# A dense layer's output product: plain 32-bit operands, one matmul in place of three of rounded parts

## The chip, the core and the metric

The kernel runs on one core of a Trainium2 chip. Its engines work side by side: TensorE (PE: matmuls; PEld: the loading of their stationary operand), VectorE (DVE), ScalarE (ACT), GpSimd (POOL) and SyncE (SP), which here only issues transfers. The metric is the device time of one execution in microseconds (us).

## The reference, cut

Attention, a layer of eight experts of which each token uses two, and a dense layer, all in 32-bit floats. 2304 tokens (4 x 576), width 512. The change touches the dense layer alone:

```python
def _moe2_ref(x, w_in, w_out):          # x (2304, 512), w_in (512, 2048), w_out (2048, 512)
    h = x @ w_in
    relu6 = np.clip(h + 3.0, 0.0, 6.0)
    g = h * relu6 / 6.0
    return (g @ w_out).astype(np.float32)
```

## The kernel before

A 32-bit matrix product is mostly made of three matmuls of rounded parts. Each operand is split into a high part, which is the number rounded to the type `float32r`, and a low part, which is the rest, in that type too; then high x high, high x low and low x high are added in the same place of PSUM (the function `three`, lines 1066 to 1072). Two products are not made so: in the attention, `v_gates` (L1113) and `outputs` (L1164) are matmuls of plain 32-bit operands, as is each transposition (L1227, L1284). `outputs` makes 1 + 2 + 3 + 4 + 5 = 15 products for each of 32 heads.

The dense layer runs over 6 tiles of 384 tokens (`T2`), and in each over 16 chunks `f` of 128 of the 2048 hidden units. For a chunk, TensorE multiplies `w_in` with the tile's transposed rows `x2t` (4 parts of the width x 3 matmuls of 384 columns) into one of banks 3 to 6. ScalarE makes `tt` from that (L752), VectorE makes `gg` from `tt` and the bank (L1041), ScalarE copies `gg` to its high part `gt[..][0]` (L755), and VectorE subtracts for the low part `gt[..][1]` (L1044). TensorE then takes the chunk into the output, in `down`: 3 groups of 128 tokens, each with three matmuls of 512 columns, added up over the 16 chunks in banks 0 to 2. TensorE's order is the input product of chunk f, then `down` of chunk f - 1. While a tile runs, the next tile's rows are gathered by GpSimd (`gather_routed`, L621), combined by VectorE (L1015, L1017) and transposed by TensorE (L1284).

Weights come in units of 512 KB (128 partitions x 1024 numbers). SP loads a unit into one of four places of `stage` (L397, in `load_w`), ScalarE rounds it to the high part (L697, `weights_hi`) and VectorE subtracts (L976, `weights_lo`), both into `wa` or `wb`. A unit's load waits until the unit three before it has been split. Experts use `wa` and `wb` in turn; the last expert's weights are in `wb`. `w_in` goes to `wa` while the last expert runs, `w_out` to `wb` after it: four units (`HEAD_UNITS`) are split ahead of the dense layer, four within its first tile.

Each engine has its own list of instructions, written out by hand and run in order; semaphores hold them together. Between the last expert tile and the dense layer the order is: the expert's output rows are moved out of PSUM to `ybuf` by ScalarE (L716) and VectorE (L995), stored to `y_slots` from ScalarE's queue (L722), and gathered back by GpSimd for the first three groups of tokens (L621); VectorE combines them, TensorE transposes, ScalarE and VectorE split the result into `x2t`, and the dense layer begins. At the end of each tile SP stores the output (L492).

Of the kernel before, what the change touches and what calls it, by code (L numbers as in the profile page):

```python
# [5 lines left out]
P = 128  # L6
F32 = mybir.dt.float32
F32R = mybir.dt.float32r
BF16 = mybir.dt.bfloat16
I32 = mybir.dt.int32  # L10
ACT = mybir.ActivationFunctionType
ALU = mybir.AluOpType
# [3 lines left out]
def build_attention_moe(nc, q_t, k_t, v, v_t, w_gates, noise, w1, w2, w_in, w_out, out):  # L16

    BH, DH, S = q_t.shape
    N, D = out.shape
# [45 lines left out]
    T2 = S2 * P  # L65
    NM = N // P
    NT2 = NM // S2
    F2C = F2 // P

    WU = 1024  # L70
    STG = 4
    WPE = 2 * DC
    HEAD_UNITS = 4
    assert WPE == FC
    assert DC * F == 4 * WU and FC * D == 4 * WU and DC * F2 == 8 * WU and F2C * D == 8 * WU
    assert USES % 3 == 0
# [1 line left out]
    with ExitStack() as ctx:  # L78
        def sb(c, name, shape, dt):
            return c.enter_context(nc.sbuf_tensor(name, shape, dt))  # L80

        def sem(name):
            return ctx.enter_context(nc.semaphore(name))
# [7 lines left out]
        bank = ctx.enter_context(nc.psum_tensor("bank", [P, 8, 512], F32))  # L91
# [54 lines left out]
        inv.close()  # L146


        moe = ExitStack()
        wb = sb(moe, "wb", [P, 16 * WU], F32R)  # L150
        inner = ExitStack()
# [11 lines left out]
        x2t = [[sb(moe, f"x2t{i}{w}", [P, DC, T2], F32R) for w in "hl"] for i in range(2)]  # L163
        tt = sb(moe, "tt", [P, T2], F32)
        gg = [sb(moe, f"gg{i}", [P, T2], F32) for i in range(2)]
        gt = [[sb(moe, f"gt{i}{w}", [P, T2], F32R) for w in "hl"] for i in range(2)]
        obuf = sb(moe, "obuf", [P, S2, D], F32)
        moe.close()

# [6 lines left out]
        def weight(slot, row, c0, width_):  # L176

            at = row + c0
            return [x[:, at % WU:at % WU + width_] for x in unit_at(slot, at // WU)]
# [7 lines left out]
        def w_in_at(c, f):  # L187
            return weight(0, c * F2, f * P, P)

        def w_out_at(f):  # L190
            return weight(1, f * D, 0, D)


        ident_made = sem("ident_made")
# [49 lines left out]
        w_split = sem("w_split")  # L244
# [6 lines left out]
        y_act = sem("y_act")  # L251
# [10 lines left out]
        h2_ready = sem("h2_ready")  # L262
        relu_ready = sem("relu_ready")
        g_ready = sem("g_ready")
        g_hi = sem("g_hi")
        g_lo = sem("g_lo")
        o2_ready = sem("o2_ready")
        o2_act = sem("o2_act")
        o2_dve = sem("o2_dve")
# [56 lines left out]
        def mlp_src(u):  # L326
            if u < 8:
                return w_in[(u // 2) * P:(u // 2 + 1) * P, (u % 2) * WU:(u % 2 + 1) * WU]
            return w_out[(u - 8) * 2 * P:(u - 7) * 2 * P, :].rearrange("(c p) n -> p c n", p=P)
# [4 lines left out]
        def _(sp):  # L334
# [54 lines left out]
            def load_w(n, src):  # L389

                num, ring, first = n
                if not first:
                    wait_reg(w_split, num - (STG - 1))
                dst = stage[:, ring, :]
                if len(src.shape) == 3:
                    dst = dst.rearrange("p (c n) -> p c n", c=src.shape[1])
                sp.dma_start(dst, src).then_inc(w_loaded[ring], 16)  # L397
# [27 lines left out]
            for h in range(2, BH):  # L425
# [12 lines left out]
                if h >= 8 and h % 3 == 2 and STG + (h - 8) // 3 < WPE:  # L438
                    u = STG + (h - 8) // 3
# [31 lines left out]
            def load_expert(e, last):  # L471
                lo, hi = tile_bounds(sp, e)
                zero_tile(e)
                with sp.Fori(lo, hi) as t:
                    for u in range(WPE):
                        load_w((WPE * t + WPE + u, u % STG, False), mlp_src(u) if last else w_src(e + 1, u))
                return hi

            with sp.Fori(0, E - 1) as e:
                load_expert(e, False)  # L480
            total = load_expert(E - 1, True)
            for u in range(WPE):
                load_w((WPE * total + WPE + u, u % STG, False), mlp_src(WPE + u))


            out_v = out.rearrange("(p m) d -> p m d", m=NM)
            with sp.Fori(0, NT2 // 2) as i2:
                for par in range(2):
                    i = 2 * i2 + par
# [141 lines left out]
        def _(act):  # L631
            a = nc.scalar
# [61 lines left out]
            def weights_hi(slot, u, t):  # L694

                act.wait_ge(w_loaded[u % STG], 16 * (2 * t + 3 + u // STG))
                a.activation(unit_at(slot, u)[0], stage[:, u % STG, :], ACT.Copy).then_inc(w_hi, 1)  # L697
# [31 lines left out]
                        expert_tile(t, par)  # L729

            _, total = tile_bounds(act, E - 1)
            for u in range(HEAD_UNITS):
                weights_hi(1, u, total)

            def x2_unit_hi(tile, par, j):
                act.wait_ge(x2_ready, S2 * tile + j + 1)
                a.activation(x2t[par][0][:, :, j * P:(j + 1) * P], bank[:, 7, :], ACT.Copy).then_inc(x2_hi, 1)
# [10 lines left out]
            def mlp_tile(i, par, first=False, last=False):  # L748
                for f in range(F2C):
                    act.wait_ge(h2_ready, F2C * i + f + 1)  # L750

                    a.activation(tt[:], bank[:, 3 + f % 4, 0:T2], ACT.Relu, bias=0.5, scale=1.0 / 6.0  # L752
                                 ).then_inc(relu_ready, 1)
                    act.wait_ge(g_ready, F2C * i + f + 1)
                    a.activation(gt[f % 2][0][:], gg[f % 2][:], ACT.Copy).then_inc(g_hi, 1)  # L755
                    if first and f % 2 == 0 and f // 2 + HEAD_UNITS < WPE:
                        weights_hi(1, f // 2 + HEAD_UNITS, total)
                    if f == 0 and not first:
                        rows_out(i - 1)
                    if f in (6, 10, 14) and not last:  # L760
                        x2_unit_hi(i + 1, 1 - par, (f - 6) // 4)
# [10 lines left out]
        def _(dve):  # L772
            d = nc.vector
# [198 lines left out]
            def weights_lo(slot, u, t):  # L972

                dve.wait_ge(w_hi, WPE * t + WPE + u + 1)
                hi, lo = unit_at(slot, u)
                d.tensor_tensor(lo, stage[:, u % STG, :], hi.bitcast(F32), ALU.subtract).then_inc(w_split, 1)  # L976
# [23 lines left out]
                    with dve.Fori(lo, hi) as t:  # L1000
                        expert_tile(t, par)
            _, total = tile_bounds(dve, E - 1)
            for u in range(HEAD_UNITS):
                weights_lo(1, u, total)

            wtok = route_tok[:].bitcast(F32)

            def combine(tile, par, j):
# [29 lines left out]
            def mlp_tile(i, par, first=False, last=False):  # L1038
                for f in range(F2C):
                    dve.wait_ge(relu_ready, F2C * i + f + 1)  # L1040
                    d.scalar_tensor_tensor(out=gg[f % 2][:], in0=tt[:], scalar=1.0, in1=bank[:, 3 + f % 4, 0:T2],  # L1041
                                           op0=ALU.min, op1=ALU.mult).then_inc(g_ready, 1)
                    dve.wait_ge(g_hi, F2C * i + f + 1)
                    d.tensor_tensor(gt[f % 2][1][:], gg[f % 2][:], gt[f % 2][0][:].bitcast(F32), ALU.subtract  # L1044
                                    ).then_inc(g_lo, 1)
                    if first and f % 2 == 0 and f // 2 + HEAD_UNITS < WPE:
                        weights_lo(1, f // 2 + HEAD_UNITS, total)
                    if f == 0 and not first:
                        rows_out(i - 1)
                    if f in (3, 7, 11) and not last:  # L1050
                        combine(i + 1, 1 - par, (f - 3) // 4)
                    if f in (6, 10, 14) and not last:
                        x2_unit_lo(i + 1, 1 - par, (f - 6) // 4)
# [10 lines left out]
        def _(pe):  # L1064
            t_ = nc.tensor

            def three(dst, sides, start, stop):

                (ah, al), (bh, bl) = sides
                t_.matmul(dst, ah, bh, start=start, stop=False)  # L1070
                t_.matmul(dst, ah, bl, start=False, stop=False)  # L1071
                return t_.matmul(dst, al, bh, start=False, stop=stop)  # L1072
# [217 lines left out]

            def down(i, f, first):

                pe.wait_ge(g_lo, F2C * i + f + 1)
                if first:
                    pe.wait_ge(w_split, WPE * total + WPE + f // 2 + 1)
                for j in range(S2):
                    last = three(bank[:, j, :], ([x[:, j * P:(j + 1) * P] for x in gt[f % 2]],
                                                 w_out_at(f)), f == 0, f == F2C - 1)
                    if f == F2C - 1:
                        last.then_inc(o2_ready, 1)  # L1300

            def mlp_tile(i, par, first=False, last=False):
                pe.wait_ge(x2_lo, S2 * i + S2)
                for f in range(F2C):
                    if not first or f >= 4:
                        pe.wait_ge(g_lo, F2C * i + f - 3)
                    if first and f == 0:
                        pe.wait_ge(w_split, WPE * total + WPE)
                    for c in range(DC):
                        product = three(bank[:, 3 + f % 4, 0:T2],  # L1310
                                        (w_in_at(c, f), [x[:, c, :] for x in x2t[par]]), c == 0, c == DC - 1)
                    product.then_inc(h2_ready, 1)

                    if f >= 1:
                        if f == 1 and not first:
                            pe.wait_ge(o2_act, 2 * i)
                            pe.wait_ge(o2_dve, i)
                        down(i, f - 1, first)
                    elif not first:
                        down(i - 1, F2C - 1, False)  # L1320
                    if f in (5, 9, 13) and not last:
                        x2_unit(i + 1, 1 - par, (f - 5) // 4)
# [38 lines left out]
```

## Time and profile before

| | |
|---|---|
| time, median of 3 runs | 1236.88 us (1235.88 to 1237.64) |
| the profiled execution's own time | 1238.39 us |
| its span, from the first instruction to the last | 1236.7 us |
| TensorE busy | 1135.5 us, 92% of the span |
| VectorE, ScalarE, GpSimd busy | 493.3, 407.1, 220.3 us |
| dense layer, first matmul to the end of the span | 820.3 to 1236.7 us |

An engine's busy time is the time in which at least one of its instructions runs. A matmul's record is longer than its share of the engine, since matmuls overlap in the array; the cost of one in a run of them is the step from its start to the next one's. Granted clock 1.00 is the full level of TensorE's clock, 2.4 GHz, and 0.50 is the lower, 1.2 GHz.

### The profile page before, as it was taken

To read this page: it belongs to the slowest core of one execution; us is meant where nothing else is said; L and a number is where in the kernel's file an instruction comes from. 1 tells how busy PE (TensorE), PEld (TensorE's weight loads), DVE (VectorE), ACT (ScalarE), POOL (GpSimd) and SP (SyncE) were. 2 spreads that over 40 slices of the span, in tenths; PEclk is the share of its full clock that TensorE was granted. 3 is DMA by queue.
4 is the path that set the end of the run, shared out by engine and by line. 5 is a ranking of instruction groups with operands and counts; after the bars stand their busy time and mean duration, and the time that the engine had idled before them with its cause. 6 is when DMAs were issued, how large, how long until landed. Compare 5 with 4: busy or idle time off the path is not lost.

```text
span 1236.7 us, 17946 instructions
## 1 busy us (share of the span) xinstructions
PE 1135.5 (92%) x6649; PEld 1040.7 (84%) x6650; DVE 493.3 (40%) x907; ACT 407.1 (33%) x755; POOL 220.3 (18%) x198
## 2 busy tenths in 40 slices
PE   2999999933899999999999999759999999999998
PEld 2999999933798888989898989659999999999997
DVE  7445545463334343333433333434333333333322
ACT  2555555410223232333323332323322222222222
POOL 5546555103101010101010110131010010100000
PEclk9999999975799999999999999969999999999999
DMA  8678878301534343435253533241011111100000
GB/s 225 134 169 207 181 172 181 79 20 43 195 124 153 112 153 127 150 113 177 92 189 108 172 111 110 108 156 34 33 33 31 43 35 42 27 32 0 26 1 26
DMA packets 80842, 127.48 MB, mean 103 GB/s; under 512 B 30786, under 2 KB 40082, under 8 KB 80792
## 3 DMA queue, kind: packets, MB, share of 16 engines
q1 hardware_dynamic: 71720, 95.06, 26.9%
q0 software_dynamic: 6768, 21.26, 5.8%
q10 hardware_dynamic: 2304, 10.49, 2.1%
q8 instruction: 32, 0.52, 0.2%
q14 instruction: 18, 0.15, 0.0%
HBM read 86.94 MB, written 30.49 MB: 95 GB/s over the span
## 4 chain that ended last, share of the span: by engine, by line
PE 90%; DVE 5%; DMA 3%; issue 1%; ACT 1%; POOL 1%; POOLq 0%; SPq 0%; ACTq 0%; DVEq 0%
PE bank L1072 23%; PE bank L1071 23%; PE bank L1070 23%; PE bank L1164 9%; PE bank L1101 3%; PE bank L1148 2%; PE bank L1147 2%; PE bank L1113 2%; PE bank L1227 1%; PE bank L1284 1%; PE bank L1127 1%; DMA xg<-x_rows,idx 1%; DMA gb<-y_slots,route_tok 1%; DMA v_aug<-in_v 1%; DVE xtl L966 1%
## 5 line engine op out<-in xcount | busy, mean ns | idle before, releaser
L1041 DVE SCALAR_TENSOR_TENSOR gg<-tt,bank 128x384 f32<-128x384 f32 x96 | 53.2, 554 | 208.1 <-ACT tt L752 208.1
L1164 PE MATMUL bank<-v_aug,ex 128*128 128x128 f32 x960 | 130.4, 279 | 1.3 <-DMA v_aug<-in_v 1.3
L1164 PEld LDWEIGHTS bank<-v_aug,ex 128*128 128x128 f32 x960 | 123.1, 193 | 3.9 <-DMA v_aug<-in_v 1.5
L829 DVE TENSOR_REDUCE negmax<-bank 128x1 fp32r<-128x576 f32 (+4 forms) x160 | 83.5, 541 | 105.5 <-PE bank L1101 105.4
L752 ACT ACTIVATE tt<-bank 128x384 f32<-128x384 f32 x96 | 47.2, 491 | 236.0 <-PE bank L1072 236.0
L660 ACT ACTIVATE ex<-bank 128x448 f32<-128x448 f32 (+2 forms) x128 | 60.9, 502 | 82.1 <-PE bank L1148 82.1
L985 DVE SCALAR_TENSOR_TENSOR ht0l<-bank,ht0h 128x320 fp32r<-128x320 f32 x64 | 30.8, 491 | 140.2 <-ACT ht0h L705 140.2
L1070 PE MATMUL bank<-xth,wa 128*128 128x320 f32 x256 | 80.6, 315 | 1.5 <-DVE xtl L966 1.5
L1071 PE MATMUL bank<-xtl,wa 128*128 128x320 f32 x256 | 80.2, 313 | 0.0
L1072 PE MATMUL bank<-xth,wa 128*128 128x320 f32 x256 | 80.2, 313 | 0.0
L1070 PE MATMUL bank<-xth,wb 128*128 128x320 f32 x256 | 79.2, 309 | 0.0
L1071 PE MATMUL bank<-xtl,wb 128*128 128x320 f32 x256 | 79.1, 309 | 0.0
L1072 PE MATMUL bank<-xth,wb 128*128 128x320 f32 x256 | 79.1, 309 | 0.0
L1101 PE MATMUL bank<-k_aux,q_aux 96*128 96x288 f32 (+2 forms) x192 | 60.6, 372 | 18.8 <-DVE k_aux L786 9.4
L705 ACT ACTIVATE ht0h<-bank 128x320 fp32r<-128x320 f32 x64 | 27.2, 437 | 153.2 <-PE bank L1072 153.2
L985 DVE SCALAR_TENSOR_TENSOR ht1l<-bank,ht1h 128x320 fp32r<-128x320 f32 x64 | 31.4, 491 | 108.5 <-ACT ht1h L705 108.5
L705 ACT ACTIVATE ht1h<-bank 128x320 fp32r<-128x320 f32 x64 | 28.0, 438 | 135.1 <-PE bank L1072 135.0
L598 POOL DMA_DIRECT2D idx<-slot_token x9 | 5.3, 594 | 371.0 <-DVE xtl L966 353.7
L621 POOL DMA_INDIRECT ga<-y_slots,route_tok x18 | 18.0, 1001 | 296.0 <-DVE x L1017 238.3
L1070 PE MATMUL bank<-x2t0h,wa 128*128 128x384 f32 x192 | 66.8, 348 | 1.5 <-DVE x2t0l L1023 1.5
L1072 PE MATMUL bank<-x2t0h,wa 128*128 128x384 f32 x192 | 65.9, 343 | 0.0
L1071 PE MATMUL bank<-x2t0l,wa 128*128 128x384 f32 x192 | 65.7, 342 | 0.0
(194 smaller groups left out, 2918.9 us busy)
## 6 DMA issues: line engine op xcount, KB each, us to landing
stage<-in_moe_w SPq DMA_DIRECT2D x64, 512.0 KB, 3.3
y_slots<-zeros SPq DMA_DIRECT2D x40, 256.0 KB, 2.3
k_raw<-in_k_t SPq DMA_DIRECT2D x30, 288.0 KB, 5.4
y_slots<-ybuf ACTq DMA_DIRECT2D x8, 768.0 KB, 3.3
v_tr<-in_v_t SPq DMA_DIRECT2D x16, 288.0 KB, 5.2
out<-obuf SPq DMA_DIRECT2D x6, 768.0 KB, 3.3
q_raw<-in_q_t SPq DMA_DIRECT2D x15, 288.0 KB, 4.0
k_aux<-k_hl SPq DMA_DIRECT2D x30, 144.0 KB, 2.7
```

Of the source, the lines that this page charges most:

```text
L660: a.activation(ex[h % 2][:, lo:hi], st_view(h, n, lo, hi), ACT.Exp, scale=SCALE).then_inc(exp_done, 1)
L705: a.activation(ht[f % 2][0][:, i * HALF:(i + 1) * HALF], bank[:, 5 + (SUB + n) % 3, 0:HALF], ACT.Relu).then_inc(h_hi, 1)
L752: a.activation(tt[:], bank[:, 3 + f % 4, 0:T2], ACT.Relu, bias=0.5, scale=1.0 / 6.0).then_inc(relu_ready, 1)
L829: d.reduce_max(negmax[h % 2][:, at[0], at[1]:at[1] + 1], max_view(t), AX.X, negate=True).then_inc(max_done, 1)
L985: d.scalar_tensor_tensor(out=at[1], in0=bank[:, 5 + (SUB + n) % 3, 0:HALF], scalar=0.0, in1=at[0].bitcast(F32), op0=ALU.max, op1=ALU.subtr ...
L1041: d.scalar_tensor_tensor(out=gg[f % 2][:], in0=tt[:], scalar=1.0, in1=bank[:, 3 + f % 4, 0:T2], op0=ALU.min, op1=ALU.mult).then_inc(g_read ...
L1070: t_.matmul(dst, ah, bh, start=start, stop=False)
L1071: t_.matmul(dst, ah, bl, start=False, stop=False)
L1072: return t_.matmul(dst, al, bh, start=False, stop=stop)
L1101: last = t_.matmul(view[:, c0:c1], q_aux[0:MROW, r, t * P:(t + 1) * P], k_aux[0:MROW, r, c0:c1], start=True, stop=True)
L1113: last = t_.matmul(flat[:, VG_AT + t * 2 * G2:VG_AT + t * 2 * G2 + WN], v_tr[pair % 2][:, t * P:(t + 1) * P], gates[:, pair % DC, :], star ...
L1164: last = t_.matmul(bank[:, O_BANK + i, t * ON:t * ON + WN], ex[h % 2][:, at:at + P], v_all[pair % 2][:, v_at:v_at + WN], start=c == 0, sto ...
```

## The change

`down` multiplies `gg` itself with `w_out` itself, both plain 32-bit numbers, in one matmul call in place of three. `gt` and its two instructions for each chunk go, and so do the split of `w_out` and its way through `stage`. `w_out` has a tile of its own, `w_out_sb`, of 32 KB for each partition, which lies where the first half of `wb` lies. Its eight loads are issued by SP in a row, once ScalarE has moved out the last expert tile's rows. The first tile's `down` waits for the load of its unit.

```diff
-    HEAD_UNITS = 4
...
+        whole = ExitStack()
+        w_out_sb = sb(whole, "w_out_sb", [P, 2 * WPE, D], F32)
+        whole.close()
         moe = ExitStack()
         wb = sb(moe, "wb", [P, 16 * WU], F32R)
...
-        gt = [[sb(moe, f"gt{i}{w}", [P, T2], F32R) for w in "hl"] for i in range(2)]
...
-        def w_out_at(f):
-            return weight(1, f * D, 0, D)
...
-        g_hi = sem("g_hi")
-        g_lo = sem("g_lo")
+        w_out_loaded = [sem(f"w_out_loaded{u}") for u in range(WPE)]
...
             total = load_expert(E - 1, True)
+            wait_reg(y_act, 3 * total)
             for u in range(WPE):
-                load_w((WPE * total + WPE + u, u % STG, False), mlp_src(WPE + u))
+                sp.dma_start(w_out_sb[:, 2 * u:2 * u + 2, :], mlp_src(WPE + u)).then_inc(w_out_loaded[u], 16)
...
-            for u in range(HEAD_UNITS):
-                weights_hi(1, u, total)
...
                     act.wait_ge(g_ready, F2C * i + f + 1)
-                    a.activation(gt[f % 2][0][:], gg[f % 2][:], ACT.Copy).then_inc(g_hi, 1)
-                    if first and f % 2 == 0 and f // 2 + HEAD_UNITS < WPE:
-                        weights_hi(1, f // 2 + HEAD_UNITS, total)
...
-            for u in range(HEAD_UNITS):
-                weights_lo(1, u, total)
...
-                    dve.wait_ge(g_hi, F2C * i + f + 1)
-                    d.tensor_tensor(gt[f % 2][1][:], gg[f % 2][:], gt[f % 2][0][:].bitcast(F32), ALU.subtract
-                                    ).then_inc(g_lo, 1)
-                    if first and f % 2 == 0 and f // 2 + HEAD_UNITS < WPE:
-                        weights_lo(1, f // 2 + HEAD_UNITS, total)
...
             def down(i, f, first):
-                pe.wait_ge(g_lo, F2C * i + f + 1)
+                pe.wait_ge(g_ready, F2C * i + f + 1)
                 if first:
-                    pe.wait_ge(w_split, WPE * total + WPE + f // 2 + 1)
+                    pe.wait_ge(w_out_loaded[f // 2], 16)
                 for j in range(S2):
-                    last = three(bank[:, j, :], ([x[:, j * P:(j + 1) * P] for x in gt[f % 2]],
-                                                 w_out_at(f)), f == 0, f == F2C - 1)
+                    last = t_.matmul(bank[:, j, :], gg[f % 2][:, j * P:(j + 1) * P], w_out_sb[:, f, :],
+                                     start=f == 0, stop=f == F2C - 1)
...
                     if not first or f >= 4:
-                        pe.wait_ge(g_lo, F2C * i + f - 3)
+                        pe.wait_ge(g_ready, F2C * i + f - 3)
```

## Rows read from the trace of the kernel before

**Rows 1.** The page: busy time of TensorE; the group of L1164's matmuls.
```profile
PE 1135.5 (92%) x6649; PEld 1040.7 (84%) x6650; DVE 493.3 (40%) x907; ACT 407.1 (33%) x755; POOL 220.3 (18%) x198
...
L1164 PE MATMUL bank<-v_aug,ex 128*128 128x128 f32 x960 | 130.4, 279 | 1.3 <-DMA v_aug<-in_v 1.3
```
**Rows 2.** Stretches: length, busy us (count) by engine, granted clock, DMA share, GB/s.
```profile
core 0: us, PE busy (x) PEld busy (x) DVE busy (x) ACT busy (x) POOL busy (x), PEclk, DMA share, GB/s
...
800.00:830.00 30.00, 13.04 (x49) 11.48 (x50) 13.65 (x18) 7.53 (x11) 13.37 (x12) 0.56 0.54 175
...
822.00:824.00 2.00, 2.00 (x8) 2.00 (x8) 0.00 (x0) 0.00 (x0) 0.00 (x0) 0.50 0.10 39
...
826.00:1232.00 406.00, 405.77 (x2060) 366.91 (x2058) 141.19 (x246) 113.63 (x221) 22.67 (x24) 1.00 0.08 26
```
**Rows 3.** Timeline of TensorE in the dense layer: start, duration, line, shapes.
```profile
932.24 0.34 PE L1071 MATMUL bank<-x2t1l,wa 128*128 128x384 f32 x1
...
933.97 0.33 PE L1072 MATMUL bank<-x2t1h,wa 128*128 128x384 f32 x1
934.15 0.39 PE L1070 MATMUL bank<-wb,gt1h 128*128 128x512 f32 x1
...
936.00 0.39 PE L1072 MATMUL bank<-wb,gt1l 128*128 128x512 f32 x1
```
**Rows 4.** Timeline of TensorE in the attention, around two runs of matmuls.
```profile
102.08 0.22 PE L1147 MATMUL bank<-q_lh,k_hl 128*128 128x128 f32 x1
102.14 0.28 PE L1148 MATMUL bank<-q_aux,k_aux 97*128 97x128 f32 x1
...
104.75 0.41 PE L1164 MATMUL bank<-v_aug,ex 128*128 128x128 f32 x2
...
104.75 1.30 PE L1164 MATMUL bank<-v_aug,ex 128*128 128x128 f32 x10
105.80 0.51 PE L1101 MATMUL bank<-k_aux,q_aux 96*128 96x288 f32 x2
```
**Rows 5.** The chain that ended last, in the gap: start, length, what.
```profile
796.22 3.14 DMA y_slots<-ybuf
...
800.24 1.76 POOL ga L621
...
802.30 7.72 DMA gb<-y_slots,route_tok
...
820.28 0.69 PE bank L1070
820.97 0.32 PE bank L1071
```
**Rows 6.** Timeline of SP's queue, VectorE and GpSimd in the gap.
```profile
801.28 3.77 SPq L397 DMA_DIRECT2D stage<-in_moe_w_out  x4
...
799.96 4.63 DVE L976 TENSOR_TENSOR wb<-stage,wb 128x1024 fp32r<-128x1024 f32 x4 [4.58 <-ACT wb L697]
...
802.30 1.97 POOL L621 DMA_INDIRECT gb<-y_slots,route_tok  x1 [0.30 <-issue]
804.58 0.94 POOL L621 DMA_INDIRECT ga<-y_slots,route_tok  x1 [0.30 <-issue]
```
**Rows 7.** Line L722, the 16 stores of expert rows to `y_slots`.
```profile
DMA to landing us min/median/max: 3.1/3.3/4.8
```
**Rows 8.** DMA queues from 806 to 808 us: q0 is GpSimd's, q1 SP's.
```profile
DMA packets 372, 0.73 MB, mean 367 GB/s; under 512 B 21, under 2 KB 21, under 8 KB 372
...
q0 software_dynamic: 7, 0.03, 5.6%
```
**Rows 9.** Groups of ScalarE and VectorE by shape, 795 to 1236.7 us.
```profile
L755 ACT ACTIVATE gt1h<-gg 128x384 fp32r<-128x384 f32 x48 | 25.2, 525 | 30.0 <-DVE gg L1041 30.0
...
L1044 DVE TENSOR_TENSOR gt1l<-gg,gt1h 128x384 fp32r<-128x384 f32 x48 | 26.8, 559 | 28.4 <-ACT gt1h L755 28.4
```
**Rows 10.** Timeline of TensorE at the end: idle time before, and its releaser, in brackets.
```profile
1229.08 0.40 PE L1072 MATMUL bank<-wb,gt0l 128*128 128x512 f32 x1
...
1229.71 0.49 PE L1070 MATMUL bank<-wb,gt1h 128*128 128x512 f32 x1 [0.23 <-DVE gt1l L1044]
```

## Prediction

> **What bounds the kernel now.** I read the page first, then the stretches, then single instructions. On the page TensorE is busy for 92% of the span, no other engine for more than 40% [rows 1]. The stretches say where that is a bound: in the dense layer, from 826 us to 1232 us, TensorE is busy for 405.77 of 406.00 us at the full clock level (1.00, which is 2.4 GHz) [rows 2]. There the time is the sum of TensorE's instructions, and work taken from another engine is worth nothing. The one other place is the gap in front of it, 800 to 830 us, where TensorE works 13 of 30 us. The chain of waits shows the gap's order: the last expert rows are stored (3.14 us), then GpSimd gathers from them (1.76 us for the first issue), a second gather lands 7.72 us after it is issued, and the dense layer's first matmul starts at 820.28 us [rows 5]. Last, the single instructions: what the kernel does now costs 0.231 us for a matmul of 512 columns (934.15 to 936.00 us is 8 steps, 1.85 / 8) and 0.173 us for one of 384 columns (932.24 to 933.97 us, 10 steps) [rows 3].
>
> **Removed from TensorE.** `down` makes 6 tiles x 16 f x 3 = 288 output products. Each is three rounded matmuls now: 3 x 0.231 = 0.694 us.
>
> **Added to TensorE.** 288 plain 32-bit products of 128x128 by 512 columns. No such shape is in the trace, so the cost is bounded.
> - The nearest rows by kind are the plain 32-bit matmuls of the attention outputs. The code calls 15 for each of 32 heads, 480, and the page counts 960 matmul records [rows 1]: one product is two records. Inside a run the first two records take 0.41 us and all ten 1.30 us, so eight more take 0.89 us: 0.111 us for a record of 128 columns [rows 4].
> - A rounded matmul of the same size, 128x128 by 128 columns, starts at 102.08 us and the next at 102.14 us: 0.06 us with the same size of stationary operand [rows 4]. A plain record thus costs almost two streams of its columns, and a product four.
> - Lower bound: with the clock at 0.50 (1.2 GHz) [rows 2] a stream of 384 columns takes 0.32 us [rows 5]. At the full level it can't be under half, 0.16 us, which is 0.213 us for 512 columns; four are 0.853 us.
> - Upper bound: four streams at the 512-column row's price, 4 x 0.231 = 0.925 us [rows 3].
> - Between them: the 0.111 us record scaled by columns gives 0.111 x 4 x 2 = 0.890 us. If only its streaming part scales (2 x 128 columns, 0.107 us by the lower bound's rate) and the other 0.0045 us is paid once for each record, it is 2 x (0.427 + 0.0045) = 0.862 us. I take the middle, 0.876 us.
>
> So each product costs 0.876 - 0.694 = 0.182 us more, and 288 of them **+52.4 us**, with bounds 288 x 0.159 = +45.8 us and 288 x 0.231 = +66.5 us.
>
> The Trainium skill, FP8 and Floating Point Precision, section TensorE Precision Notes, says that true 32-bit products take four passes through the array; that page speaks against this change, whose point is one matmul for three. The skill's TensorE: Matmul & The Clock Gate, section "Wait — 56ns, not 53.3ns?", puts a warm pass of 512 columns at 215.7 ns, where this trace has 231 ns for a rounded one; by the page's figure for the four new passes alone the term would be an estimated 288 x (0.863 - 0.694) = +48.7 us.
>
> **Changing kinds.** Each of 96 f now goes from rounded matmuls to plain ones and back. In the attention rows the first two plain records after a rounded one take 0.41 us to the end of the second [rows 4], and one record alone lasts 0.279 us [rows 1]; the first step is thus 0.41 - 0.28 = 0.13 us against 0.111 us later. I take 0.02 us each, **+1.9 us**, bounds 0 and +3.8 us (twice that).
>
> **Removed from ScalarE and VectorE.** 96 copies to `gt` hi at 0.525 us and 96 subtractions at 0.559 us [rows 9], and the split of eight `w_out` units. TensorE's full queue hides all of it [rows 2]; without that cover the two would be on the path between `gg` and `down`, 1.1 us for each f. They are on it once, at the end: TensorE runs its last-but-one product group until about 1229.08 + 0.23 = 1229.31 us and starts the last at 1229.71 us, after `gt1l` [rows 10]. With `gg` alone, ready 1.1 us earlier, and a longer group ahead of it, this wait goes: **-0.4 us**.
>
> **w_out moved.** Four of its eight units are now loaded during the last expert tile and four at 801.28 us, one behind each split [rows 6]. After the change SP waits until ScalarE has moved out the last expert rows (just ahead of 796.22 us, when the row store is issued [rows 5]), then issues eight loads, 4.2 MB, at 0.37 us or more apiece. Behind that wait on SP stand only these loads and then the output stores, the first of which can't be due before a tile is through (about 70 us later). The first product that reads `w_out` comes after 24 input matmuls, some 7 us behind 820.28 us, so the loads are hidden there: at the 367 GB/s of a full stretch [rows 8] they and the row store's 0.77 MB take 13.5 us, to about 811 us. What they collide with lies ahead of it, on the chain of the gap:
> - The last row store (3.14 us alone). The slowest of the kernel's 16 such stores, whatever ran beside it, took 4.8 us [rows 7]: 0 to +1.7 us, I take +1.5 us.
> - The first two gathers' issue took 1.76 and 1.97 us, beside VectorE's four splits of `w_out`, which ran from 799.96 to 804.59 us; the next took 0.94 us [rows 6]. The splits go: -0.8 us on the path for the first and up to -1.0 us for the second. The second's landing counts from its start and was held by transfers, so I count 0.8 us.
> - Its landing, 7.72 us with four `w_out` loads beside it [rows 5], will have eight loads, started 5 us earlier. I leave it at 7.7 us.
>
> Sum of the gap: **+0.7 us**. Lower bound -5 us (the store undisturbed, and the landing as short as 3.1 us, the shortest store of rows 7); upper bound +6.7 us (second rival).
>
> **Sum.** The profiled execution took 1238.4 us (its span is 1236.7 us). 1238.4 + 52.4 + 1.9 - 0.4 + 0.7 = 1293.0 us. The median of the runs is 1.5 us under the profiled one, so I forecast **1291.5 us**, 4.4% slower. By the bounds of the product alone (with the edge at 0 and 3.8 us) it is 1283 to 1307 us.
>
> **Rivals.**
> 1. *The record's price is a floor, and each of the two records streams its columns once* (chance 5%). For it: every plain record in the trace has only 128 columns, so none shows how the price grows; the 0.111 us could be the loading of a 32-bit stationary operand. Against it: the rounded matmul of the same stationary size needs 0.06 us [rows 4]. A product would be 2 x 0.231 = 0.463 us, the term 288 x (0.463 - 0.694) = -66.5 us, and the time about 1238.4 - 66.5 + 2.2 - 1.5 = 1172.6 us. It decides from 0.343 us for a record: below that the change is faster.
> 2. *The row store stands behind the eight loads* (13%). For it: in 806 to 808 us, with four gathers in flight, their queue got 5.6% of the engines and SP's queue the rest [rows 8]; sharing was not even. If the row store waits in this way until the loads are through, gathers start at about 811 us and not 799.4 us. The second lands some 1.2 + 3.5 us after that, undisturbed, 816.7 us instead of 810.0 us: +6.7 us in place of +0.7 us, 1297.5 us. Against it: both are issued at about the same moment, and none of 16 stores took over 4.8 us [rows 7]. The skill's DMA: Bandwidth & Descriptors, section "Queues, rings and completion order", says that each engine takes turns between queues, packet by packet; by it the store would be at most doubled, which is inside my +1.5 us or close to it, while the 5.6% stretch does not look like turns.
> 3. *Nothing but the removed work counts*, the product costing the same (1%): 1238.4 - 0.4 + 0.7 - 1.5 = 1237 us. No row speaks for it; four streams would have to run at the price of three.
>
> **How the numbers follow.** My forecast has 81%; its own range is 1283 to 1307 us. Rival 2 lies inside it. Leaving out rival 1 and the far ends of the bounds, 1282 to 1307 us holds 8 in 10 with some to spare. Runs agree to about 0.2%, so faster or slower counts from there: faster 5% (rival 1), the same 1% (rival 3), slower 94%.
>
> **What would show it.** In the changed profile: the line of the new product with 576 matmul records (some may be missing), starting 0.43 to 0.46 us apart; the steps between rounded matmuls unchanged at 0.173 us; TensorE without idle time from about 827 us to the end; first matmul of the dense layer between 815 and 827 us; the last row store landing after 3.1 to 4.8 us; the first two gathers issued in 0.94 us each. The forecast is wrong if records start 0.23 us apart (rival 1), if the store takes over 10 us (rival 2), or if the steps of the rounded matmuls change beside plain ones.

## The result and the profile after

The changed kernel takes 1281.63 us in the median (1281.2 to 1282.11, 4 runs), the kernel before 1236.85 us; the ratio is 1.036, interval [1.0343, 1.0378]. It is slower, as forecast, by 44.8 us and not by 54.6 us: 0.4 us under 1282 us, the lower end of the range. The profiled execution took 1281.83 us, 43.4 us more than the profiled one of before.

The page (busy us, share and count of each engine; then the group of the new product) and the stretches of the gap and of the dense layer answer to [rows 1, 2]:

```profile
PE 1178.2 (92%) x6361; PEld 983.4 (77%) x6362; DVE 431.8 (34%) x803; ACT 351.4 (27%) x651; POOL 220.1 (17%) x198
...
L1283 PE MATMUL bank<-w_out_sb,gg 128*128 128x512 f32 x576 | 262.6, 592 | 0.0
```
```profile
800.00:830.00 30.00, 14.52 (x53) 11.92 (x54) 6.81 (x11) 2.77 (x5) 11.53 (x12) 0.59 0.63 225
...
826.00:1276.00 450.00, 449.53 (x1764) 310.90 (x1762) 84.43 (x146) 62.37 (x122) 22.66 (x24) 1.00 0.07 23
```

VectorE and ScalarE lost 61.5 and 55.7 us of work, and TensorE stayed the bound all through the layer. The new line has 576 records, two for each of 288 products. Its steps are in TensorE's timeline, which answers to [rows 3]:

```profile
934.52 2.74 PE L1283 MATMUL bank<-w_out_sb,gg 128*128 128x512 f32 x6
936.70 0.74 PE L1056 MATMUL bank<-x2t1h,wa 128*128 128x384 f32 x1
937.27 0.34 PE L1057 MATMUL bank<-x2t1l,wa 128*128 128x384 f32 x1
...
939.18 1.02 PE L1283 MATMUL bank<-w_out_sb,gg 128*128 128x512 f32 x2
```

Six records end 1.72 us later than two (2.74 - 1.02), so a record costs 0.43 us and a product 0.86 us. The rounded matmul behind the run is listed from 936.70 us, just behind the last plain record's start; but the next one starts at 937.27 us, and 934.52 + 6 x 0.43 + 0.17 = 937.27. So nothing is lost at the change of kind, and I read the early start as no more than the way in which the record is written. A chunk takes 939.18 - 934.52 = 4.66 us; in the kernel before it took 4.19 us.

The gap, by the chain that ended last (start, length, what), against [rows 5]:

```profile
795.12 5.25 DMA y_slots<-ybuf
...
801.24 0.94 POOL ga L621
...
802.49 6.04 DMA gb<-y_slots,route_tok
...
818.80 0.68 PE bank L1056
```

From the last row store to the layer's first matmul it was 820.28 - 796.22 = 24.06 us and is 818.80 - 795.12 = 23.68 us. The store is 2.1 us longer, the first gather's issue 0.8 us shorter, the second gather's landing 1.7 us shorter. From that first matmul to the end of the span it was 1236.7 - 820.28 = 416.4 us and is 1280.2 - 818.80 = 461.4 us: +45.0 us. The store itself was issued 1.1 us earlier, in code that the change doesn't touch; the same changed kernel in e10 issues it at 796.07 us, so this differs from run to run. By the two profiles the span is thus longer by 45.0 - 0.4 - 1.1 = 43.5 us, and all of the loss is in the dense layer. At the layer's start some matmuls still step at the lower clock level, 0.32 us each (see e10): 18 in the kernel before and 16 here, which takes 0.3 us off the +45.0 us.

### The profile page after: what moved, and what is told of

The parts are those of the page before. It is cut to its first block, busy times and chain, and to the rows that moved or that the text cites. A ratio compares the mean times of both kernels' runs of the same rounds, so it can differ in the third digit from the quotient of the medians.

```text
span 1280.2 us, 17169 instructions
## 1 busy us (share of the span) xinstructions
PE 1178.2 (92%) x6361; PEld 983.4 (77%) x6362; DVE 431.8 (34%) x803; ACT 351.4 (27%) x651; POOL 220.1 (17%) x198
## 4 chain that ended last, share of the span: by engine, by line
PE 90%; DVE 4%; DMA 3%; issue 1%; ACT 1%; POOL 1%; POOLq 0%; SPq 0%; ACTq 0%; DVEq 0%
PE bank L1283 19%; PE bank L1056 17%; PE bank L1057 17%; PE bank L1058 17%; PE bank L1150 8%; PE bank L1087 2%; PE bank L1134 2%; PE bank L1133 2%; PE bank L1099 2%; PE bank L1213 1%; PE bank L1270 1%; PE bank L1113 1%; DMA xg<-x_rows,idx 1%; DMA v_aug<-in_v 1%; DVE xtl L960 0%
## 5 line engine op out<-in xcount | busy, mean ns | idle before, releaser
L1283 PE MATMUL bank<-w_out_sb,gg 128*128 128x512 f32 x576 | 262.6, 592 | 0.0
L1283 PEld LDWEIGHTS bank<-w_out_sb,gg 128*128 128x128 f32 x576 | 107.5, 189 | 92.3 <-issue 92.3
L1056 PE MATMUL bank<-x2t0h,wa 128*128 128x384 f32 x192 | 81.3, 424 | 1.5 <-DVE x2t0l L1014 1.5
L1056 PE MATMUL bank<-x2t1h,wa 128*128 128x384 f32 x192 | 81.8, 426 | 0.0
```

The source lines that it names most:

```text
L1283: last = t_.matmul(bank[:, j, :], gg[f % 2][:, j * P:(j + 1) * P], w_out_sb[:, f, :], start=f == 0, stop=f == F2C - 1)
```

## The experiments

Ten runs, on two chips. Beside them the kernel before had medians of 1237.4 to 1237.9 us; so ratios are compared, and, from the profiles, the time from the dense layer's first matmul to the end of the span ("the layer") and from the last row store's issue to that first matmul ("the gap").

**e1: the load part undone.** The product stays plain; `w_out` comes through `stage` again.

```diff
-            wait_reg(y_act, 3 * total)
-                sp.dma_start(w_out_sb[:, 2 * u:2 * u + 2, :], mlp_src(WPE + u)).then_inc(w_out_loaded[u], 16)
+                load_w((WPE * total + WPE + u, u % STG, False), mlp_src(WPE + u))
...
+            def w_out_copy(u):
+                act.wait_ge(w_loaded[u % STG], 16 * (2 * total + 3 + u // STG))
+                a.activation(w_out_sb[:, 2 * u:2 * u + 2, :].rearrange("p c n -> p (c n)"), stage[:, u % STG, :],
+                             ACT.Copy).then_inc(w_split, 1)
```

> The changed kernel with the load part undone: w_out comes through stage again (four units while the last expert runs, four behind the copies), ScalarE copies each unit unrounded into w_out_sb; the product stays one plain matmul. My theory: the price of the change is the product on TensorE, and the load part is worth about 2 us either way. Without eight loads beside it the last row store is back from 5.25 us to about 3.1 us, and with no VectorE split beside it the first gathers' issue stays 0.94 us, so the dense layer starts about 2 us earlier: 1279.5 us against 1281.6 us. Rival (the loads ahead of the gathers decide the gap): 1275 us or less. Rival (the loads are hidden anyway): 1281.6 us.

Measured: 1279.1 us, ratio 1.0346 [1.0327, 1.0364]. Its chain in the gap:

```profile
794.90 3.14 DMA y_slots<-ybuf
...
798.92 0.95 POOL ga L620
...
800.17 6.54 DMA gb<-y_slots,route_tok
...
816.98 0.68 PE bank L1066
```

The store is back at 3.14 us and the gap is 22.08 us, 1.6 us shorter than in the changed kernel. The store gave back 2.1 us and the second gather's landing took 0.5 us longer, so the eight loads beside the gap cost 1.6 us. The load part as a whole is worth 2 us or less (the ratios, 1.0346 and 1.036, have overlapping intervals), and the price is elsewhere.

**e2: as e1, but with three rounded matmuls.** The low parts are left out: rounded `gg` and `w_out` stand in all three places.

```diff
-                    last = t_.matmul(bank[:, j, :], gg[f % 2][:, j * P:(j + 1) * P], w_out_sb[:, f, :],
-                                     start=f == 0, stop=f == F2C - 1)
+                    g_ = gg[f % 2][:, j * P:(j + 1) * P]
+                    w_ = w_out_sb[:, f, :]
+                    last = three(bank[:, j, :], ([g_, g_], [w_, w_]), f == 0, f == F2C - 1)
```

> As e1_staged, but the product is three rounded matmuls again. It leaves out the low parts: the rounded g and the rounded w_out are used in all three places, so ScalarE and VectorE do as little as in the changed kernel and the output is not the reference's. My theory: it differs from e1_staged by the product alone, 288 x (0.860 - 0.694) = 47.8 us less, about 1231.7 us, with the input product's steps at 0.173 us as in the changed kernel, because ScalarE and VectorE work less beside them. Rival (those steps shortened from 0.1752 to 0.1733 us because plain matmuls stand beside them): the steps are back at 0.175 us and the time is 2.2 us longer, 1233.9 us. Rival (the two instructions for each chunk were part of the bound): clearly under 1231 us.

Measured: 1233.9 us, ratio 0.9976 [0.9964, 0.9987], 45.2 us under e1 on the same chip. The layer takes 1229.7 - 813.97 = 415.7 us, as in the kernel before (416.4 us), though ScalarE and VectorE have two instructions fewer for each chunk. So these two were worth nothing beyond the wait at the end, and the product alone makes the difference. I had expected the input product's steps to stay at 0.173 us and 1231.7 us in all; the first rival was right about these steps and the time, as e2's timeline shows:

```profile
930.35 0.35 PE L1066 MATMUL bank<-x2t1h,wa 128*128 128x384 f32 x1
930.53 0.34 PE L1067 MATMUL bank<-x2t1l,wa 128*128 128x384 f32 x1
930.71 0.34 PE L1068 MATMUL bank<-x2t1h,wa 128*128 128x384 f32 x1
930.89 0.33 PE L1066 MATMUL bank<-x2t1h,wa 128*128 128x384 f32 x1
```

Steps of 0.18 us stand between those of 0.17 us. The mean step of the input product, worked out from the starts in the timeline over some 80 chunks (840 to 1210 us), is 0.1754 us before, 0.1756 us in e2, 0.1735 us in the changed kernel, 0.1736 us in e1. It goes with the kind of matmul beside it, not with ScalarE's and VectorE's work, which e2 leaves as light as in the changed kernel. Over 12 x 96 steps that is 1152 x 0.0019 = 2.2 us.

**e3 and e4: the plain product in pieces of 256 and of 128 columns.**

```diff
-                    last = t_.matmul(bank[:, j, :], gg[f % 2][:, j * P:(j + 1) * P], w_out_sb[:, f, :],
-                                     start=f == 0, stop=f == F2C - 1)
+                    for h in range(0, D, 256):
+                        last = t_.matmul(bank[:, j, h:h + 256], gg[f % 2][:, j * P:(j + 1) * P],
+                                         w_out_sb[:, f, h:h + 256], start=f == 0 and h == 0,
+                                         stop=f == F2C - 1 and h == D - 256)
```

> The changed kernel with each plain product made in two halves of 256 columns. My theory, a record streams its columns twice at 2.4 GHz and pays some 0.0035 to 0.0045 us once: records 0.217 us apart, 4 x 0.217 = 0.868 us for a product in place of 0.860 us, +2.3 us, 1284 us. Rival (the whole price grows with the columns, as one of my two readings had it): records 0.215 us apart, no change, 1281.6 us. Rival (the price of short records is a floor set by loading the stationary operand): records over 0.23 us apart, over 1295 us.

> The changed kernel with each plain product made in four quarters of 128 columns. My theory (columns streamed twice plus a small part paid once for each record): records 0.111 us apart as in the attention rows, 8 x 0.111 = 0.888 us for a product, +8.1 us, 1289.7 us. Rival (the price only grows with the columns): 0.1075 us apart, 1281.6 us. Rival (a floor under short records): over 0.12 us apart, over 1310 us.

Measured: 1284.9 us, ratio 1.0386 [1.0368, 1.0404], and 1294.4 us, 1.0461 [1.0444, 1.0479]. TensorE's timeline of e3:

```profile
931.05 2.75 PE L1284 MATMUL bank<-w_out_sb,gg 128*128 128x256 f32 x12
933.46 0.53 PE L1056 MATMUL bank<-x2t1h,wa 128*128 128x384 f32 x1
933.82 0.34 PE L1057 MATMUL bank<-x2t1l,wa 128*128 128x384 f32 x1
...
935.73 0.59 PE L1284 MATMUL bank<-w_out_sb,gg 128*128 128x256 f32 x2
```

Twelve records end 2.16 us later than two (2.75 - 0.59): 0.216 us each. And of e4:

```profile
827.48 2.84 PE L1284 MATMUL bank<-w_out_sb,gg 128*128 128x128 f32 x24
832.24 2.84 PE L1284 MATMUL bank<-w_out_sb,gg 128*128 128x128 f32 x24
```

A chunk there takes 4.76 us, 0.10 us more than in the changed kernel: with 2.09 us for the input product, 24 records have 2.67 us, 0.111 us each as in [rows 4]. So a record takes 0.111, 0.216 and 0.430 us for 128, 256 and 512 columns. Twice the columns at 0.4167 us for 1000 (half the step of the lower clock level, as in the prediction's lower bound) is 0.107, 0.213 and 0.427 us; what is left, 0.003 to 0.004 us, does not grow with the columns. There is no floor down to 128 columns. e3's 0.216 us lies between the two readings (0.217 and 0.215 us); it is e4 that decides, with 0.111 us against 0.1075 us. The layer is 463.8 us in e3 (+2.4 us against the changed kernel, expected +2.3) and 473.4 us in e4 (+12.0 us, expected +8.1). Chunk by chunk, 9.9 of e4's 12.0 us lie evenly on the 96 chunks, 1.9 us on one chunk with a pause that the view of waits puts to "issue" (1.6 us there), and the rest at the start, at the lower clock level. e3 has such a pause too, 0.7 us on one chunk, so that its agreement with +2.3 us is in part luck.

**e5: kinds of matmul interleaved.** One plain product behind each of the last three parts of the next input product.

```diff
+                        if c >= 1:
+                            if f >= 1:
+                                if f == 1 and c == 1 and not first:
+                                    pe.wait_ge(o2_act, 2 * i)
+                                    pe.wait_ge(o2_dve, i)
+                                down(i, f - 1, first, [c - 1])
+                            elif not first:
+                                down(i - 1, F2C - 1, False, [c - 1])
```

> The changed kernel with another order on TensorE: the three plain products of a chunk stand one behind each of the last three of the four parts of the next chunk's input product, so that kinds change three times for each chunk in each direction, not once: 192 more pairs of changes. My theory from the changed kernel's trace (a rounded matmul behind a plain run starts effectively 0.43 us after the last plain record's start, with nothing lost): the same time, 1281.6 us, within 1 us. Rival (my prediction's term of 0.02 us for a change to plain): +3.8 us, 1285.4 us. Rival (a change of kind drains the array, some 0.1 us): +19 us, 1301 us.

Measured: 1287.1 us, ratio 1.0398 [1.0375, 1.0421]: neither. But the steady chunk is unchanged:

```profile
930.29 1.02 PE L1283 MATMUL bank<-w_out_sb,gg 128*128 128x512 f32 x2
...
934.95 1.02 PE L1283 MATMUL bank<-w_out_sb,gg 128*128 128x512 f32 x2
```

It takes 4.66 us with three changes in each direction, as with one. What the order cost is a new wait of TensorE, as the view of waits shows (us in total, times, longest):

```profile
PE bank L1283 <- ACT obuf L743: 2.7, 5, 0.6
```

Five times, once a tile, the first product of a tile comes earlier than ScalarE has moved the last tile's rows out of its bank. The chunks tell what it cost, since the waits are listed shorter than the time they take: of the layer's 466.0 - 461.4 = 4.6 us, 4.1 us lie on these five chunks, which take 5.32 to 5.56 us in place of 4.66 us, and the rest behind the last chunk, where the last product waits for `gg` (0.4 us in the same view). Every other chunk is within 0.01 us of the changed kernel's. My term for a change of kind is refuted: 192 more pairs of changes cost nothing that can be read. I had overlooked the wait.

**e6: the eight loads behind the first two gathers.**

```diff
             wait_reg(y_act, 3 * total)
+            sp.wait_ge(g_loaded[0], 32)
```

> The changed kernel with the eight w_out loads issued only after the first two gathers have landed. My theory: the loads beside the gap cost it 2.1 us in the last row store (5.25 us, 3.1 us alone) and some 2.5 us in the landing of the second gather (6.04 us, 3.5 us alone); both go, the dense layer starts 4.6 us earlier, 1277 us. The loads then run from about 804 us to 816 us, still ahead of the first product at about 821 us. Rival (transfers in the gap are hidden or limited by something else): 1281.6 us. Rival (the loads now come too late, or slow the next gathers): the first product waits, over 1281.6 us.

Measured: 1281.4 us, but with six runs from 1276.6 to 1283.0 us; ratio 1.0346 [1.0324, 1.0369], no difference that can be told from the changed kernel. The profiled run, one of the two quick ones, shows where the wait went:

```profile
793.31 3.13 DMA y_slots<-ybuf
...
797.32 0.94 POOL ga L622
...
803.77 6.71 DMA gb<-y_slots,route_tok
...
815.11 0.68 PE bank L1057
```

The store is short again, but now the sixth gather, issued at 803.77 us beside the loads, lands 6.71 us later and holds the chain. The collision was moved by four gathers, not removed. The time is inconclusive; the place of the wait is not.

**e7: the kernel before, with the split of the first four w_out units behind the making of x2t** on both engines (VectorE in the same way), and so the loads of the other four behind the gathers.

```diff
-            for u in range(HEAD_UNITS):
-                weights_hi(1, u, total)
...
             for j in range(S2):
                 x2_unit_hi(0, 0, j)
+            for u in range(HEAD_UNITS):
+                weights_hi(1, u, total)
```

> The kernel before (three rounded matmuls) with one thing moved: the split of the first four w_out units stands behind the making of the first tile's x2t on ScalarE and VectorE, not ahead of it, so the loads of the other four units, which wait for it, come behind the first gathers too. My theory: the first gathers' issue falls from 1.76 and 1.97 us to 0.94 us each, the second lands 3.5 us after its issue and not 7.72 us, the dense layer starts about 6 us earlier: 1231 us against 1236.9 us. Rival (the gap is bound by the row store and fixed delays): 1236 to 1237 us. Rival (the split now delays the first chunks): no gain, TensorE idle between 820 and 830 us.

Measured: 1232.6 us, ratio 0.9954 [0.9936, 0.9972]. Its chain:

```profile
793.20 3.14 DMA y_slots<-ybuf
...
797.22 0.94 POOL ga L621
...
798.47 3.59 DMA gb<-y_slots,route_tok
...
811.35 1.06 ACT wb L697
```

The second gather lands in 3.59 us and not 7.72 us, the issues take 0.94 us, and the gap is 812.32 - 793.20 = 19.1 us against 24.1 us (the layer's first matmul is at 812.32 us by the timeline). The chain now runs through the split; it holds the first product by 0.2 us only.

**e8: the kernel before, with bf16 parts of g and w_out.** bf16 is a float type of 16 bits; the output product is less exact.

```diff
-        gt = [[sb(moe, f"gt{i}{w}", [P, T2], F32R) for w in "hl"] for i in range(2)]
+        gt = [[sb(moe, f"gt{i}{w}", [P, T2], BF16) for w in "hl"] for i in range(2)]
...
+        w_out_hl = [sb(parts, f"w_out_{w}", [P, F2C, D], BF16) for w in "hl"]
```

> The kernel before with the parts of g and w_out held as bf16 in place of the rounded 32-bit type, still high and low and three matmuls; the output product is less exact. It asks why a rounded stream of 512 columns takes 0.2318 us where each stream of a plain record takes 0.215 us. My theory (the rounded 32-bit type itself streams slower than the clock): bf16 parts take about 0.217 us, 864 x 0.0148 = 12.8 us less, 1224 us. Rival (three short instructions for one operand, or the loading of the stationary operand, set the 0.2318 us): no change, 1237 us.

Measured: 1224.7 us, ratio 0.9886 [0.9868, 0.9904]. In its timeline eight steps take 933.27 - 931.53 = 1.74 us, 0.217 us each, against 0.231 us in [rows 3]:

```profile
931.53 0.39 PE L1085 MATMUL bank<-w_out_h,gt1h 128*128 128x512 bf16 x1
931.76 0.38 PE L1086 MATMUL bank<-w_out_l,gt1h 128*128 128x512 bf16 x1
...
933.27 0.38 PE L1087 MATMUL bank<-w_out_h,gt1l 128*128 128x512 bf16 x1
```

The layer is 403.2 us, 13.2 us less. With the same count of instructions it is the type of the operands that makes a rounded matmul of 512 columns slow. Whether it acts by the streaming or by the loading of the stationary operand, e8 doesn't separate: a load's record is shorter too, 0.099 us in place of 0.188 us. For the streaming speaks that the loss over 2.4 GHz grows with the columns (0.018 us for 512, 0.014 us for 384), and that plain matmuls, whose load lasts 0.189 us, don't have it.

**e9: e7 and e8 together**, since each beat both kernels.

> The two edits that beat the kernel before, together: bf16 parts of g and w_out (the output product is less exact), and the split of the first four w_out units behind the making of the first x2t. My theory: the two act in different places, the dense layer's steps (13.2 us less in e8) and the gap (4.9 us less in e7), so they add up: 18 us under the kernel before, about 1219 us. Rival (the gap's gain is eaten by the first chunks, which now wait for the split while TensorE is faster): 1222 us or more.

Measured: 1219.7 us, ratio 0.9856 [0.9841, 0.9871]. The two add up (13.3 and 5.3 us apart, 18.0 us together).

**e10: the changed kernel once more.**

> The changed kernel once more, unedited, on a chip beside other kernels. My theory: the time from the dense layer's first matmul to the end of the span is a property of the program, 461.4 us within 0.5 us, while what comes ahead of it differs from run to run by the landing of gathers; so the ratio to the kernel before is 1.036 again within its interval. Rival (chips or placements differ in TensorE's steps): another dense layer, off by over 1 us.

Measured: 1281.95 us, ratio 1.0352 [1.0336, 1.0368], the same. The layer is 460.2 us, 1.2 us less than the 461.4 us that I had expected within 0.5 us. The chain says why: at the layer's start, input matmuls with steps of 0.32 us, the lower clock level, number 16 with the longer first one in the changed kernel's profile and 8 in e10's, and each costs 0.15 us more than one at the full level. The steady chunk is 4.66 us in both. Comparisons of the layer hold to about 1 us for this reason.

## Why the prediction was wrong

The direction, TensorE as the bound and the four streams were right; the size missed by 9.8 us: 4.6 us in the product's price, 4.1 us in the matmuls beside it, 1.1 us in the gap. Step by step:

- **The output product**, forecast at 0.876 us and +52.4 us: measured 0.86 us, 288 x (0.86 - 0.694) = +47.8 us. This is the first failed step, a term that was sized too high. I had two readings of the 0.111 us record and took the middle; e3 and e4 show that the second was right (streaming at 2.4 GHz, and a few ns paid once for each record: 0.862 us). The rounded row of the same shape, my upper bound, was a misleading neighbour: e8 shows that its 8% over the clock go with the rounded type. The Trainium skill, FP8 and Floating Point Precision, section TensorE Precision Notes, has four passes; the trace agrees, with two records of 0.43 us, each twice the 0.213 us of 512 columns. The Trainium skill, TensorE: Matmul & The Clock Gate, section "Wait — 56ns, not 53.3ns?", has 215.7 ns for a warm pass of 512 columns; plain records (0.43 / 2) and bf16 matmuls (0.217 us) agree, the rounded 32-bit type (0.231 us) does not.
- **Changing kinds, and the steps beside them**, forecast at +1.9 us and unchanged: measured nothing for the changes (the changed kernel's trace and e5), and -2.2 us for the input product's steps (e2). This is the second failed step, and the only term that came out beyond the bounds it was given (0 to +3.8 us): with unchanged steps the time would have been 1283.8 us, inside the range. The sum took these steps from one chunk of [rows 3], 0.173 us, as the price of the kernel before. But that chunk stands right behind four transpositions, which are plain 32-bit matmuls; the next one stands behind rounded ones:

```profile
931.62 0.60 PE L1284 MATMUL bank<-ident,x 128*128 128x128 f32 x4
...
936.40 0.34 PE L1071 MATMUL bank<-x2t1l,wa 128*128 128x384 f32 x1
...
938.33 0.39 PE L1070 MATMUL bank<-wb,gt0h 128*128 128x512 f32 x1
```

  Eleven steps take 934.15 - 932.24 = 1.91 us in the first and 938.33 - 936.40 = 1.93 us in the second. In the same trace 14 of the 15 chunks behind transpositions step 0.174 us in the mean, and the 72 others between 838 and 1212 us 0.176 us. So the row that was read was an exception, and the kernel before already showed that steps shorten behind plain matmuls. The prediction named such a change as a sign that it is wrong, and it came. The term of 0.02 us for a change rested on a first step of 0.13 us in the attention; e4's records, of 128 columns too, have a first step of 0.11 us (one ends after 0.27 us, two after 0.38 us), so the size of the record isn't the reason, and what lengthened it there stays open.
- **The gap**, forecast at +0.7 us: -0.4 us. The store took 5.25 us and not 4.6 us, a little over the slowest of the kernel before; the issue gave back the 0.8 us; the landing took 6.04 us where I left 7.7 us. Rival 2, the store behind all loads, did not happen: by the DMA view, 3.8 of the loads' 4.2 MB had been moved by 811 us, while the store landed at 800.4 us. From 795 to 801 us ScalarE's queue, which has the store, got 51.0% of the engines and SP's 47.6%, so this sharing was even. (The rival's own sum is 1.0 us too high: 811 + 1.2 + 3.5 is 815.7 us and not 816.7 us.)
- **The end**, forecast at -0.4 us: in the changed trace nothing releases TensorE late behind 826 us, so it held.
- **The work taken from ScalarE and VectorE**, forecast as worth nothing in the layer: held (e2 against the kernel before, 415.7 and 416.4 us).

The sum: 47.8 - 2.2 - 0.4 - 0.4 = 44.8 us, the difference of the medians. That they agree so exactly is luck: the two profiles differ by 43.5 us, 1.1 us of it ahead of the store, and the lower clock level alone moves the layer by about 1 us. Rival 1 (streams once) is refuted by 0.43 us a record, rival 3 (the product costs the same) by the +47.8 us. The range failed because its lower end was the product's lower bound with every other term at the value I took (and 0 for the kinds); that the other terms could come out lower at the same time, as they did (-2.2 and -0.4 us for +1.9 and +0.7 us), was not in it.

## What to carry to other kernels

One instruction in place of three is not a third of the work: count the streams of columns. A plain 32-bit matmul here is two records, each as long as two streams, so it replaces three rounded streams by four, and in a stage that TensorE bounds this costs 288 x 0.166 us, whatever it takes off the other engines. When a price has to be carried from a short row to a long one, write it as a part for each column and a part for each record and ask which row fixes which. When a step is read from one chunk, look at what stands ahead of that chunk, and compare it with the mean over many. And a load that is "hidden" may still lie beside a short store or gather on the path; here moving four loads and a split out of the way of two gathers was worth 5 us.

## What the runs showed of the hardware

- A plain 32-bit matmul is two records, each as long as two streams of its columns at the clock (0.430 us for 2 x 512). A rounded 32-bit one takes about 8% more than its stream at the clock (0.231 us for 512, 0.213 us at 2.4 GHz), bf16 2% more (0.217 us). At the lower clock level the rounded one showed no such loss: 0.32 us for 384 columns is 1.2 GHz exactly.
- Rounded matmuls of 384 columns step 0.1754 us beside rounded ones of 512 columns, 0.1735 to 0.1741 us beside plain or bf16 ones; in the kernel before, chunks behind plain transpositions have the shorter step too. Why is open; e2 excludes the work of ScalarE and VectorE.
- A gather's issue on GpSimd takes 0.94 us alone and 1.76 to 1.97 us beside VectorE's split of weights; without the split (the changed kernel, e7) these two take 0.94 us, and one later gather of the changed kernel 1.14 us.
- The time at the lower clock level behind the gap differs from run to run of one program: 16 slow steps (granted clock 0.50) or 8.
